# Slot records read in two groups, and the weight set taken from the lowest bit of the expert's order

### What does this kernel compute?

```python
attn_out = _attn_ref(**attn_kwargs)                 # 4 x 8 heads, 576 positions, head size 64, block mask
x = np.ascontiguousarray(attn_out.transpose(0, 2, 1, 3)).reshape(B * S, H * D)   # 2304 x 512
x = _moe_ref(x=x, **moe_kwargs)                     # dense 512 -> 1024 -> 512
return _moe2_ref(x=x, **moe2_kwargs)

# _moe2_ref: N, D, E, F = 2304, 512, 8, 1024
expert_idx = np.argmax(logits, axis=1)
for e in range(E):
    mask = expert_idx == e
    h = np.maximum(x[mask] @ w1[e], 0.0)
    out[mask] = gate_w[mask, None] * (h @ w2[e])
```

### Which lines change?

The 24 records behind the fourth were all issued ahead of the second half of the next expert's pieces and counted on one semaphore, whose full count the loop waits for. Now six of them (columns 4 to 9) come first, on that semaphore, then pieces 4 to 7, and then the other 18 records on a new semaphore. VectorE's loop is cut in two: slots 2 to 7 wait for the first group, later ones for the second. TensorE reads the expert's order from the table and takes its lowest bit for the set, where it read a second table entry (which holds that same bit).

```diff
-AHEAD, LEAST = 2, 3
+AHEAD, LEAST, NEAR = 2, 3, 10
...
-        def over_slots(eng, used, slot):
-
-            with eng.Fori(AHEAD, TILES) as s:
+        def over_slots(eng, used, slot, near_slot=None):
+
+            if near_slot:
+                with eng.Fori(AHEAD, NEAR - 2) as s:
+                    near_slot(s)
+            with eng.Fori(NEAR - 2 if near_slot else AHEAD, TILES) as s:
                 slot(s)
...
                 load_pairs(expert, 2, range(4))
-            for s in range(4, SCOLS):
+            for s in range(4, NEAR):
                 load_records(s, entry(sp, "row0", s, 0, RECORDS - P), ld_rec[4])
             with sp.If(orders > 1):
                 load_pairs(expert, 2, range(4, SPLITS))
+            for s in range(NEAR, SCOLS):
+                load_records(s, entry(sp, "row0", s, 0, RECORDS - P), ld_rec[5])
...
-            def index(s):
+            def index(s, near=True):
                 dve.wait_ge(g_done, s * 16)
                 dve.wait_ge(xt_ready, s)
                 if type(s) is int:
                     dve.wait_ge(ld_rec[s], 16)
+                elif near:
+                    dve.wait_ge(ld_rec[4], 16 * (NEAR - 4))
                 else:
-                    dve.wait_ge(ld_rec[4], 16 * (SCOLS - 4))
+                    dve.wait_ge(ld_rec[5], 16 * (SCOLS - NEAR))
...
-            over_slots(dve, used, one_slot)
+            over_slots(dve, used, one_slot, lambda s: one_slot(s, near=True))
...
             def one_slot(s):
                 order = entry(pe, "order", s, 1, E)
-                par = entry(pe, "spar", s, 0, 1)
+                par = order & 1
                 pe.wait_ge(xt_lo, s + 1)
```

More of the change, by code:

```diff
@@ L205, in build @@
         s_rec = [sem(f"records_scattered{n}") for n in range(len(BATCHES))]
-        ld_rec = [sem(f"slot_records_loaded{n}") for n in range(5)]
+        ld_rec = [sem(f"slot_records_loaded{n}") for n in range(6)]
         x2t_ready = sem("x2_transposed")
@@ L1233, in y_out, with dve_slot @@
                 nc.vector.tensor_scalar(yrow, OE[:], perm[:, bass.ds(s, 1), 1], None, ALU.mult).then_inc(y_done, 1)
-            def dve_slot(s, order=None, into=None):
+            def dve_slot(s, order=None, into=None, near=False):
                 if order is not None:
@@ L1240, in dve_slot @@
                     split_lo(order, into, (2,))
-                index(s + 2)
+                index(s + 2, near)
                 xt_lo_out(s + 1)
@@ L1312, in _, with one_slot @@
             used = entry(dve, "used", 0, 1, SLOTS)
-            def one_slot(s):
+            def one_slot(s, near=False):
                 split = entry(dve, "split", s, 0, 1)
@@ L1317, in one_slot @@
                     other = entry(dve, "spar", s, 0, 1)
-                    dve_slot(s, order, bass.ds(1 - other, 1))
+                    dve_slot(s, order, bass.ds(1 - other, 1), near)
                 with dve.If(split < 1):
-                    dve_slot(s)
-            over_slots(dve, used, one_slot)
+                    dve_slot(s, near=near)
+            over_slots(dve, used, one_slot, lambda s: one_slot(s, near=True))
         @block.tensor
```

### What does the profiler show before the change?

The page is one execution under the profiler, slowest core; times in us unless marked ns, Lnnn a source line. Parts: engine busy times, 40 slices in busy tenths (PEclk is TensorE's granted clock), DMA queues, the critical chain, the costliest instruction groups (busy, mean ns, idle before and its releaser), DMA issues.

```text
span 707.5 us, 14790 instructions
## 1 busy us (share of the span) xinstructions
PE 654.7 (93%) x4245; PEld 531.6 (75%) x4246; DVE 450.5 (64%) x1057; ACT 325.5 (46%) x699; POOL 218.8 (31%) x306
## 2 busy tenths in 40 slices
PE   2999999999899999999999898649999979999993
PEld 2888888888688888878888676538788767778782
DVE  5898989887338989899999855343222277273221
ACT  2777777777244444444444641422122265162120
POOL 3766576665011312221153433111111111111111
PEclk9999999999999999999999999969999998999998
DMA  6233433431300101010132232253111177140110
GB/s 164 83 100 116 129 104 94 127 99 44 120 30 31 60 30 59 30 60 31 46 91 102 82 99 100 82 197 101 44 44 44 44 259 248 64 149 30 44 45 24
DMA packets 33575, 61.01 MB, mean 86 GB/s; under 512 B 9713, under 2 KB 10865, under 8 KB 33410
## 3 DMA queue, kind: packets, MB, share of 16 engines
q1 hardware_dynamic: 29602, 50.06, 22.3%
q0 software_dynamic: 3936, 10.51, 4.6%
HBM read 47.24 MB, written 13.84 MB: 86 GB/s over the span
## 4 chain that ended last, share of the span: by engine, by line
PE 82%; DVE 5%; SPq 4%; issue 4%; ACT 2%; DMA 1%; POOL 0%; DVEq 0%; ACTq 0%; POOLq 0%
PE OE L1558 14%; PE H L1444 14%; PE HE L1558 13%; PE OUT L1454 12%; PE ring L1358 7%; PE O L1373 7%; PE S L1347 6%; PE HTP L1552 2%; PE TR L1474 2%; PE S L1340 2%; SPq L317 2%; SPq L427 1%; PE XTP L1536 1%; DMA raw<-in_w 1%; DVE wx L1207 1%
## 5 line engine op out<-in xcount | busy, mean ns | idle before, releaser
L1558 PE MATMUL OE<-wx,t_hi 128*128 (+1 forms) x320 | 105.0, 410 | 16.7 <-DVE t_lo L1226 15.6
L1558 PE MATMUL HE<-wx,x_hi 128*128 (+1 forms) x320 | 104.3, 408 | 1.2 <-DVE x_lo L1221 0.9
L504 POOL TENSOR_SCALAR prob<-prob,rinv 128x512 f32<-128x512 f32 (+2 forms) x144 | 84.4, 605 | 60.0 <-DVE rinv L857 60.0
L611 ACT ACTIVATE prob<-S,nmax 128x512 f32<-128x512 f32 (+2 forms) x144 | 77.8, 561 | 32.6 <-DVE nmax L849 32.6
L1454 PE MATMUL OUT<-wx,t_hi 128*128 128x512 f32 x288 | 90.7, 396 | 1.0 <-DVE t_lo L954 1.0
L964 DVE SCALAR_TENSOR_TENSOR dot<-x,emb_b 128x512 bf16<-128x512 f32 x120 | 90.7, 791 | 0.0
L1444 PE MATMUL H<-wx,x_hi 128*128 128x512 f32 x288 | 82.4, 409 | 2.2 <-DVE x_lo L924 1.9
L1558 PEld LDWEIGHTS OE<-wx,t_hi 128*128 128x128 f32 x320 | 58.0, 191 | 29.1 <-issue 17.8
L849 DVE TENSOR_REDUCE nmax<-S 128x1 f32<-128x512 f32 (+2 forms) x144 | 65.7, 510 | 11.1 <-PE S L1350 10.6
L1558 PEld LDWEIGHTS HE<-wx,x_hi 128*128 128x128 f32 x320 | 58.0, 190 | 18.2 <-issue 7.3
L747 ACT ACTIVATE scr<-HE 128x512 f32<-128x512 f32 x40 | 23.9, 597 | 103.0 <-PE HE L1558 102.0
(11 more groups left out here) (200 smaller groups left out, 1187.6 us busy)
## 6 DMA issues: line engine op xcount, KB each, us to landing
raw<-in_w SPq DMA_DIRECT2D x40, 512.0 KB, 4.8
k_raw<-in_kT SPq DMA_DIRECT2D x16, 288.0 KB, 3.1
x_rows<-x SPq DMA_DIRECT2D x18, 256.0 KB, 2.3
vm<-in_v_main SPq DMA_DIRECT2D x16, 256.0 KB, 2.5
wraw<-in_w_moe SPq DMA_DIRECT2D x16, 256.0 KB, 3.1
x_rows_ahead<-x SPq DMA_DIRECT2D x14, 256.0 KB, 2.1
q_raw<-in_qT SPq DMA_DIRECT2D x16, 144.0 KB, 3.0
q_raw<-in_qT SPq DMA_DIRECT2D x16, 128.0 KB, 2.7
```

Source lines behind the costliest of these rows:

```text
L504: nc.gpsimd.tensor_scalar(p, p, rinv[:, r:r + 1], 1.0, ALU.mult, ALU.mult).then_inc(norm_done, 1)
L611: nc.scalar.activation(prob[:, POFF[name]:POFF[name] + width], scores_of(name), ACT.Exp, bias=nmax[:, r:r + 1], accum_out=psum_[:, r:r + 1 ...
L1558: mm = T.matmul(to, x[:, k, :], wx[:, bass.ds(par, 1), part, chunk, :].rearrange("p o n -> p (o n)"), start=(first and n == 0), stop=(last ...
```

### How fast was the old version?

| | |
|---|---|
| median of three runs | 710.92 us |
| the profiled execution | 709.21 us |
| its span | 707.5 us |
| TensorE busy (matmul) | 654.7 us, 93% |
| VectorE busy | 450.5 us, 64% |
| ScalarE busy | 325.5 us, 46% |
| GpSimd busy | 218.8 us, 31% |
| mean granted TensorE clock | 0.973 of full speed |
| TensorE busy in 450 to 460 / 460 to 470 us | 4.81 / 0.89 us of 10 |
| chain that ended last: TensorE / VectorE / SyncE's queue | 82% / 5% / 4% |

### Did it help?

Change in run time: -3.0%.

The changed kernel took 688.84 us (median of four runs, 687.01 to 690.62) against 710.14 us for the kernel before; the ratio is 0.9702, with a 95% interval of 0.9668 to 0.9737. Timed again on another occasion it took 690.11 us (five runs, 688.69 to 690.41) beside 708.87: ratio 0.9722 (0.9699 to 0.9744). So it is faster by some 19 to 21 us, where 15.6 was forecast.

A forecast was written before the change was run, and what follows sets the result against it. The prediction took TensorE to be held at the loop's start by VectorE, which waited for 24 record loads. Its terms were 710.9 - 14.0 - 1.5 - 0.4 = 695.0 us; it predicted 695.3 us, range 692 to 701.

The forecast's parts named there:

- The wait: At the start of the loop over slots, TensorE's 14.00 us stop behind VectorE and the record loads should go whole.
- The half clock behind the wait: Twelve matmuls behind TensorE's gap took 4.33 us; without the gap they should need 2.8, saving 1.5 us more.
- The second table read: Between TensorE's slots, matmul starts 0.33 us apart against 0.23 inside; 18 steps hold at most 1.8 us, 0.5 counted.
- The sum: Whole kernel: 710.9 - 14.0 - 1.5 - 0.4 = 695.0 us; 695.3 us was predicted, range 692 to 701.
- The two parts taken as additive: Record groups and lowest bit, gains added: ratio 0.975, 691 us; if the bit is worth more without the stop, 0.970, 688.
- The way to a slower kernel: TensorE's sequencer reworks the lowest bit at 60 weight reads a slot: 27 us more, 722 us; slower had chance 0.05.
- The second loop on VectorE: Cutting VectorE's loop over slots in two was expected to cost some tenths of a us.
- the later records: The other 18 record loads (19 us) go behind the next weights; first wanted in slot 8, six slots of 12.6 us on.
- The remaining weight pieces: Loads of the next weights leave up to 15 us earlier, about as far ahead of TensorE's place as before.
- the stop at the second weight change: TensorE's stalls at the later weight changes should stay; no size was given.

### Why was the prediction wrong?

The main cause of the measured gain is a wait for records that were not yet needed. It was forecast at 14.0 us, with 1.5 for the half clock behind it; with the two groups of records alone the kernel took 694.31 us against 708.95, 14.6 less. But the whole was forecast at 695.3 us, in a range of 692 to 701, and came out at 688.84, and at 690.11 in a second set of runs, below the range both times. The step that failed is the worth of the second table read, by which TensorE got the number of the weight set at the head of each slot: counted at 0.5 us, it measured some 4 to 5.

**The wait: right.** Before, VectorE stood for 14.92 us at a copy that needed one column of the records, as one semaphore counted all 24 loads, and TensorE stood for 14.00 us behind it. After, VectorE has no idle time before that copy and TensorE none before the matmuls that had waited. Nothing took the place of the wait but a stop of 0.5 us in the next slot, where ScalarE was held up by a piece of the next weights.

**The half clock behind the wait: right in the profile.** In the kernel before, the granted clock was 0.50 from 460 to 470 us, within and behind the stop, and the 12 matmuls that followed took 4.33 us. With the stop filled by 58 unused matmuls it was 1.00 and they took 2.75. The time of that kernel, 708.07 us against 708.95, can't tell 1.6 us from none.

**The second table read: mis-sized, 0.5 us for some 4 to 5.** The forecast looked at one step between two slots, 0.33 us from a matmul's start to the next against 0.23 inside a slot, took the difference for all that the read holds ("at most 1.8 us" in 18 slots) and counted 0.5. But a second delay of the same size stands behind the first: the slot's first two matmuls last 0.72 us where they last 0.62 without the read. In a plain slot, one in which no weights are split, the 18 opening matmuls took 4.33 us with the read and 4.12 without. The rows for it lay open: 0.72 against 0.62, and 18 matmuls at the 0.229 us of the spacing inside a slot make 4.12. At the loop's start, where TensorE is idle, the read held 0.54 us (idle 0.85 before, 0.31 after), and in the last two slots, which stand inside a condition, 0.39 and 0.47 (12.77 and 12.86 from slot to slot against 12.38 and 12.39). With the 15 slots between at 0.2, that makes 4.4 (0.54 + 15 x 0.2 + 0.86), an upper estimate, as it counts the slots with a stop in full. One read put back into the changed kernel cost 5.1 us (695.23 against 690.11), the set read from the table in place of the bit 4.2 (694.31), and the bit alone took 4.3 off the kernel before (704.68 against 708.95; 3.1 by the ratio).

**The sum.** Part of the distance is not the read's. The forecast started from 710.92 us for the kernel before, which measured 710.14, 708.95 and 708.87 in the three sets of runs. As a gain, 15.6 us were forecast, 18.9 at the lower end of the range, and 21.3 and 18.8 measured. The terms of the forecast add up to 695.0, and the 0.3 to 695.3 has no term.

**The two parts taken as additive: right, as far as the runs can tell.** The groups alone measured 14.6 us and the bit alone 4.3, both together 18.8. The 0.54 us that the bit saves at the loop's start should be lost in the open wait when it stands alone; that is less than these medians resolve.

**The way to a slower kernel: not there.** It was that the lowest bit be worked out at each of 60 reads of the weights in a slot. The instruction stream has one such operation a slot. The 60 was a misreading too: 12 of a slot's 60 TensorE instructions are transposes, which read no weights, so 48 reads are left.

**The second loop on VectorE, and the later records: their cost is nil in the rows.** The forecast allowed some tenths for cutting VectorE's loop in two; the six plain slots that hold VectorE's step from one loop to the other take 12.38 us each. The 18 later records were all issued by 475.4 us and first wanted in slot 8, which opens at 519. The remaining weight pieces left 18.1 us earlier (448.14 for 466.26) where up to 15 was forecast, and the stop at the second weight change stayed, as forecast.

**What is left.** The first four runs of the changed kernel lie 1.3 us under the other five, and their intervals of the ratio overlap. In the profiled pair, 1.0 us lay ahead of the change, where the clock of the one was lower in three stretches, and some 1.7 (2.35 less three slots of 0.2) at a stop further on, after which the kernel before ran at the half clock. A second profile of the changed kernel has neither difference and ends 19.4 us before the kernel before. They are the execution's, not the change's.

The Trainium skill ("Advanced Engine Details and Errata", Sequencer Loop) has the sequencer push engine instructions into a queue and start a control instruction in its own microcode. The traces agree so far: a read at a slot's head holds 0.54 us where TensorE is idle, and 0.2 us, the rest being hidden, behind a slot of matmuls. That the length of the queue sets how much is hidden is a guess from this and was not tested.

### What carries over to other kernels?

Where one semaphore counts a batch of loads, ask which load its first reader needs: six of 24 were enough here, and the other 18 had kept TensorE standing for 14 us. Price an instruction that the engine's sequencer does at a loop's head by the whole first piece of the loop against count times the plain spacing, not by one gap, and don't scale it: with the lowest bit kept for the set, a second read cost 0.37 us a slot and a third 0.70 more. What is saved ahead of an open wait is lost in it: with the bit alone, TensorE came to the wait 0.54 us sooner and stood the longer.

### What did the runs show of the hardware?

A plain slot of 48 products and 12 transposes took 12.38 us with one table read and the bit; with two reads 12.58, or 12.75 where the bit was formed as well; with three and the bit 13.44. The third read costs 0.7 to 0.9 us, though TensorE is busy to the end of the slot before. In the version at 12.75 the step into the slot is 0.44 us in place of 0.23, the next is 0.1 longer as well, and the matmuls behind go three in 0.70 us in place of 0.686; why is open.

Of two executions of the changed kernel, one stood for 3.1 us at the second weight change and then ran at a granted clock of 0.50, the other stood for 2.0 us and kept 1.00. The length of the stop doesn't decide alone: at the same place, a stop of 2.93 us (two groups, with the set read from the table) was followed by 0.50, and stops of 2.95 (the kernel before, with the first wait filled by matmuls) and 3.04 us (the changed kernel with one read more) were not. At the loop's start, a stop of 2.11 us in one of these runs was followed by 0.50, and one of 2.0 us in others was not. A difference of 1 to 2 us between two profiles of this kernel can be no more than that.
